# Fused attention and two MLPs on one core: q and k of two heads turned together, split afterwards

## The edit

Both heads of a pair are loaded side by side, so that one [96, 128] transpose turns two heads at once (12 transposes a pair). ScalarE copies the turned q and k to `turned`; GpSimd splits them there, k straight into `k_stack` on the partitions on which its head lies, q into `q_high` and `q_low`. DMAs then move each half to the other 64 partitions (k) or into `q_stack` (q): ten moves a pair. Turns are at the second visit of a step, four visits a pair. For the first pair the split is done by ScalarE and VectorE out of PSUM, and its first four tiles are scored in four products of 64 rows from `q_high`, `q_low` and the native half of `k_stack`. One chunk's early weight splits are spread over more steps.

The core of the diff, without most of the removed lines, which stand above:

```diff
-    QK_LOADS, V_LOADS = 2 * 16, 4 * 16
+    QK_LOADS, V_LOADS = 4 * 16, 4 * 16
+    K_MOVES, Q_HI_MOVES, Q_LO_MOVES = 4 * 16, 3 * 16, (2 * 16, 3 * 16)
+    NSPLIT = 9
+    DIRECT_TILES = 4
     PREP_AT = P
...
-            qk_raw = sb(att, "qk_raw", [NB, 2, 2, 2 * NBT, D])
-            qk_halves = sb(att, "qk_halves", [NB, 2, 2 * NBT, 2 * D])
+            qk_raw = sb(att, "qk_raw", [NB, 2, 2, NBT, 2, D])
+            turned = sb(att, "turned", [P, 2, 2, S])
+            q_high = sb(att, "q_high", [P, S], F32R)
+            q_low = sb(att, "q_low", [P, S], F32R)
...
+        def turn_bank(p, y):
+            bank = (ps_pt[:, 0, :], ps_pt[:, 1, :], ps_o, ps_rem)[y] if p < 2 else ps_rem
+            return bank[:, PREP_AT:PREP_AT + HALF]
         def prep_part(y):
...
+            return y // 2, slice(y % 2 * HALF, (y % 2 + 1) * HALF)
+        def turn_tiles(p):
+            if p == 1:
+                return [(0, 0)] * 4
+            return [(TPP * p - p % 2 - 14 + 2 * y, 1) for y in range(4)]
+        K_PIECES = (slice(0, HALF), slice(HALF, S))
+        Q_PIECES = (slice(0, G1), slice(G1, S))
+        K_HI_PARTS, K_LO_PARTS, Q_HI_PARTS, Q_LO_PARTS = (1, 2), (4, 6), 7, (8, 9)
+        def split_tiles(p):
+            if p == 1:
+                return (0, 0, 0, 0, 2, 2, 4, 4, 6)
+            return [TPP * p - p % 2 + d for d in (-10, -10, -10, -8, -8, -6, -6, -4, -4)]
+        TURNS = [(at, p, y) for p in range(1, NPAIR) for y, at in enumerate(turn_tiles(p))]
+        SPLITS = [(at, p, part) for p in range(1, NPAIR) for part, at in enumerate(split_tiles(p))]
+        def turns_at(b, t):
+            return [(p, y) for at, p, y in TURNS if at == (TPB * b + t - t % 2, t % 2)]
+        def turns_before(b, t):
+            return sum(1 for at, p, y in TURNS if at < (TPB * b + t - t % 2, t % 2))
...
+        def native(head):
+            return slice(D * head, D * head + D)
+        def other(head):
+            return slice(D - D * head, 2 * D - D * head)
+        def q_place(head, cols):
+            if head == 0 or cols.stop <= 4 * P:
+                return cols
+            return slice(cols.start + REM, cols.stop + REM)
+        def q_parts(head, cols):
+            if head == 0 or cols.stop <= 4 * P:
+                return (cols,)
+            return slice(cols.start, 4 * P), slice(4 * P, cols.stop)
...
+            def load_qk(p):
+                par = p % 2
+                if p >= 2:
+                    sp.wait_ge(prep_turned, 4 * (p - 1))
                 for x in range(2):
...
+                    for head in range(2):
+                        sp.dma_start(qk_raw[:, par, x, :, head, :], qk_view[x][p][:, head]
+                                     ).then_inc(qk_loaded[par], 16)
...
+            def move_k(p):
+                for head in range(2):
+                    if p == 0:
+                        sp.wait_ge(first_hi_done, 4)
+                    else:
+                        sp.wait_ge(split_done, NSPLIT * (p - 1) + K_HI_PARTS[head])
+                    sp.dma_start(k_stack[other(head), p % 2, head, 1, :].bitcast(F32),
+                                 k_stack[native(head), p % 2, head, 0, :].bitcast(F32)).then_inc(
+                                     k_moved, 16)
+                for head in range(2):
+                    if p == 0:
+                        sp.wait_ge(first_lo_done, 4)
+                    else:
+                        sp.wait_ge(split_done, NSPLIT * (p - 1) + K_LO_PARTS[head])
+                    sp.dma_start(k_stack[other(head), p % 2, head, 0, :].bitcast(F32),
+                                 k_stack[native(head), p % 2, head, 1, :].bitcast(F32)).then_inc(
+                                     k_moved, 16)
+            def move_q(p):
+                if p == 0:
+                    sp.wait_ge(first_hi_done, 6)
+                else:
+                    sp.wait_ge(split_done, NSPLIT * (p - 1) + Q_HI_PARTS)
+                for head in range(2):
+                    for cols in q_parts(head, slice(0, S)):
+                        sp.dma_start(
+                            q_stack[native(head), p % 2, head, q_place(head, cols)].bitcast(F32),
+                            q_high[native(head), cols].bitcast(F32)).then_inc(q_hi_moved, 16)
+                for piece in range(2):
+                    if p == 0:
+                        sp.wait_ge(first_lo_done, 6)
+                    else:
+                        sp.wait_ge(split_done, NSPLIT * (p - 1) + Q_LO_PARTS[piece])
+                    for head in range(2):
+                        for cols in q_parts(head, Q_PIECES[piece]):
+                            sp.dma_start(
+                                q_stack[other(head), p % 2, head, q_place(head, cols)].bitcast(F32),
+                                q_low[native(head), cols].bitcast(F32)).then_inc(
+                                    q_lo_moved[piece], 16)
...
+            for p in range(NPAIR):
+                move_k(p)
+                if 0 < p < NPAIR - 2:
+                    load_qk(p + 2)
+                move_q(p)
+                load_v(p)
+                if p == 0:
+                    load_qk(2)
+                if p in (0, 1, 6, NPAIR - 3):
+                    load_chunk((0, 1, 6, NPAIR - 3).index(p))
...
+            def split_qk(p, part):
+                done = NSPLIT * (p - 1)
+                raw = turned[:, p % 2]
+                if part < 2:
+                    if part == 0:
+                        pool.wait_ge(prep_copied, 4 * (p - 1) + 2)
+                        if p >= 2:
+                            pool.wait_ge(scores_ready, TPP * (p - 1))
+                    rows = native(part)
+                    nc.gpsimd.tensor_scalar(k_stack[rows, p % 2, part, 0, :], raw[rows, 0, :], 1.0,
+                                            1.0, ALU.mult, ALU.mult).then_inc(split_done, 1)
+                elif part < 6:
+                    head, cols = (part - 2) // 2, K_PIECES[part % 2]
+                    rows = native(head)
+                    pool.wait_ge(split_done, done + K_HI_PARTS[head])
+                    nc.gpsimd.tensor_tensor(k_stack[rows, p % 2, head, 1, cols], raw[rows, 0, cols],
+                                            k_stack[rows, p % 2, head, 0, cols],
+                                            ALU.subtract).then_inc(split_done, 1)
+                elif part == 6:
+                    pool.wait_ge(split_done, done + K_LO_PARTS[1])
+                    pool.wait_ge(prep_copied, 4 * (p - 1) + 4)
+                    pool.wait_ge(q_hi_moved, Q_HI_MOVES * p)
+                    for piece in range(2):
+                        pool.wait_ge(q_lo_moved[piece], Q_LO_MOVES[piece] * p)
+                    if p == 1:
+                        pool.wait_ge(scores_ready, DIRECT_TILES)
+                    nc.gpsimd.tensor_scalar(q_high[:], raw[:, 1, :], 1.0, 1.0, ALU.mult,
+                                            ALU.mult).then_inc(split_done, 1)
+                else:
+                    cols = Q_PIECES[part - 7]
+                    pool.wait_ge(split_done, done + Q_HI_PARTS)
+                    nc.gpsimd.tensor_tensor(q_low[:, cols], raw[:, 1, cols], q_high[:, cols],
+                                            ALU.subtract).then_inc(split_done, 1)
...
+            EARLY_SPLITS = {TPP * p - 3: piece for p, piece in zip(
+                range(1, NPAIR, 2), ((0, 0), (0, 1), (0, 2), (1, 0), (1, 1), (1, 2), (2, 0)))}
             DRAIN_SPLITS = {0: (2, 1), 1: (2, 2), 5: (3, 0), 6: (3, 1), 7: (3, 2)}
             def step(b, j):
                 t0 = 2 * j - LEAD
+                split_before = sum(1 for at, p, part in SPLITS if at < TPB * b + t0)
+                if positive(split_before):
+                    pool.wait_ge(split_done, split_before)
                 for t in (t0 - 2, t0 - 1):
                     if tile_lives(b, t):
                         normalise(b, t)
...
+                for at, p, part in SPLITS:
+                    if at == TPB * b + t0:
+                        if part in (1, 4, 5):
+                            pool.wait_ge(split_done, NSPLIT * (p - 1) + part)
+                            if positive(min(TPB * b + t0, NTILE)):
+                                pool.wait_ge(norm_done, min(TPB * b + t0, NTILE))
+                        split_qk(p, part)
+                if TPB * b + t0 in EARLY_SPLITS:
+                    m, part = EARLY_SPLITS[TPB * b + t0]
                     split_chunk(m, (part,))
...
+            def first_high(y):
+                which, cols = prep_part(y)
+                act.wait_ge(prep_turned, y + 1)
+                src = turn_bank(0, y)
+                if which == 0:
+                    for head in range(2):
+                        rows = native(head)
+                        nc.scalar.activation(k_stack[rows, 0, head, 0, cols], src[rows],
+                                             ACT.Copy).then_inc(first_hi_done, 1)
                 else:
...
```

(205 more changed lines are left out.)

## The program it belongs to

```python
B, H, S, D = 4, 8, 576, 64;  d_model, d_ff = 512, 2048
scores = scale * np.matmul(q, k.transpose(0, 1, 3, 2))
thresh = np.max(scores, axis=-1, keepdims=True) - tau
scores = np.where(scores >= thresh, scores, -1000000000.0)
scores = scores - np.max(scores, axis=-1, keepdims=True)
attn = np.exp(scores); attn = attn / (np.sum(attn, axis=-1, keepdims=True) + 1e-09)
x = np.matmul(attn, v)                      # then (B, S, H * D) -> (2304, 512)
h = x @ w_in                                # MLP 1
g = np.where(h >= 1, h, np.where(h <= -1, 0.0, (h + 1) ** 2 / 4)); x = g @ w_out
h = x @ w_in; out = (h - np.tanh(h)) @ w_out   # MLP 2, other weights
```

## The kernel as it stood

| what | value |
|---|---|
| median of 3 runs (lowest, highest) | 1124.94 us (1123.64, 1124.95) |
| profiled execution: its time, its span | 1123.62 us, 1121.7 us |
| granted TensorE clock | 1.00 |
| busy in the span: PE, PEld | 1095.4 us (98%), 927.2 us (83%) |
| DVE, ACT, POOL | 647.5 us (58%), 428.3 us (38%), 324.2 us (29%) |
| attention's matmuls on PE | scores 672, q and k turns 384, probabilities turned 576 + 80, times v 672: 2384, or 149 a pair |
| chain that ended last | PE 90%, DVE 6%, ACT 2%, issue 1%, DMA 1% |
| chain, by lines of the MLPs | L938 33%, L964 33% |
| moves of k | 32 of 288 KB, 4.0 us from issue to landing |

### Profiler output for the unedited kernel

The page is one execution under the profiler, slowest core; times in us unless marked ns, Lnnn a source line. Parts: engine busy times, 40 slices in busy tenths (PEclk is TensorE's granted clock), DMA queues, the critical chain, the costliest instruction groups (busy, mean ns, idle before and its releaser), DMA issues.

```text
span 1121.7 us, 17096 instructions
## 1 busy us (share of the span) xinstructions
PE 1095.4 (98%) x6128; PEld 927.2 (83%) x6128; DVE 647.5 (58%) x1483; ACT 428.3 (38%) x819; POOL 324.2 (29%) x379
## 2 busy tenths in 40 slices
PE   4999999999999999999999999999999999999998
PEld 4777787778768888888889998988888888899997
DVE  5888888888956554454455578743433433433432
ACT  4888888888834332232233232211111111111111
POOL 4867676767775300000000048440000000000000
PEclk9999999999999999999999999999999999999999
DMA  6443434243234000000000013110010010010101
GB/s 133 98 102 65 97 76 85 65 96 84 52 94 150 1 1 1 1 1 1 1 1 1 1 51 119 57 39 0 1 38 1 1 38 1 1 38 1 29 1 29
DMA packets 92705, 46.18 MB, mean 41 GB/s; under 512 B 58832, under 2 KB 84432, under 8 KB 92624
## 3 DMA queue, kind: packets, MB, share of 16 engines
q1 hardware_dynamic: 92624, 45.10, 16.3%
HBM read 30.93 MB, written 4.72 MB: 32 GB/s over the span
## 4 chain that ended last, share of the span: by engine, by line
PE 90%; DVE 6%; ACT 2%; issue 1%; DMA 1%; SPq 0%; ACTq 0%; DVEq 0%
PE ps_h L938 33%; PE ps_y L964 33%; PE ps_scores L833 8%; PE ps_o L917 8%; PE ps_pt L847 5%; PE ps_rem L804 3%; DVE neg_max L669 1%; DVE act_out L712 1%; DVE g_lo L725 1%; PE ps_rem L852 1%; DVE g_hi L722 1%; ACT mid L562 1%; DVE mid L709 1%; DMA k_stack<-k_stack 0%; ACT q_stack L506 0%
## 5 line engine op out<-in xcount | busy, mean ns | idle before, releaser
L938 PE MATMUL ps_h<-x_halves,w_late 128*128 128x512 f32 (+1 forms) x1440 | 316.0, 368 | 0.0
L938 PEld LDWEIGHTS ps_h<-x_halves,w_late 128*128 128x128 f32 x1440 | 263.7, 188 | 36.2
L565 ACT ACTIVATE act_out<-ps_h 128x512 f32<-128x512 f32 (+1 forms) x80 | 44.5, 556 | 330.8 <-PE ps_h L938 327.6
L964 PE MATMUL ps_y<-g_hi,w_late 128*128 128x512 f32 (+1 forms) x480 | 146.7, 368 | 2.9 <-DVE g_lo L725 2.9
L964 PE MATMUL ps_y<-w_late,g_hi 128*128 128x512 f32 x432 | 142.2, 390 | 0.0
L716 DVE TENSOR_TENSOR act_out<-ps_h,act_out 128x512 f32<-128x512 f32 (+1 forms) x80 | 51.0, 638 | 145.8 <-ACT act_out L565 145.8
L669 DVE TENSOR_REDUCE neg_max<-ps_scores 128x1 f32<-128x576 f32 x144 | 103.3, 753 | 44.2 <-PE ps_scores L833 43.7
L722 DVE CAST g_hi<-act_out 128x512 fp32r<-128x512 f32 (+1 forms) x160 | 74.5, 466 | 90.4 <-PE ps_y L964 87.1
L382 POOL TENSOR_SCALAR prob<-prob,row_inv 128x576 f32<-128x576 f32 x144 | 106.2, 749 | 69.9 <-DVE row_inv L701 66.7
L725 DVE TENSOR_TENSOR g_lo<-act_out,g_hi 128x512 fp32r<-128x512 f32 (+1 forms) x160 | 120.6, 754 | 5.5
L515 ACT ACTIVATE expd<-ps_scores,neg_max 128x576 f32<-128x576 f32 x144 | 102.1, 742 | 45.5 <-DVE neg_max L669 45.5
(11 more groups left out here) (88 smaller groups left out, 1612.8 us busy)
## 6 DMA issues: line engine op xcount, KB each, us to landing
k_stack<-k_stack SPq DMA_DIRECT2D x32, 288.0 KB, 4.0
w_raw<-in_moe_w_in_dram SPq DMA_DIRECT2D x24, 256.0 KB, 2.8
w_raw<-in_moe_w_out_dram SPq DMA_DIRECT2D x24, 256.0 KB, 3.0
out_dram<-xy SPq DMA_DIRECT2D x18, 256.0 KB, 3.0
qk_raw<-in_q_dram SPq DMA_DIRECT2D x15, 288.0 KB, 4.1
qk_raw<-in_k_dram SPq DMA_DIRECT2D x15, 288.0 KB, 4.7
v_keys<-in_v_dram SPq DMA_DIRECT2D x32, 128.0 KB, 2.2
w_raw_late<-in_moe_w_in_dram SPq DMA_DIRECT2D x8, 256.0 KB, 5.3
```

The lines of the kernel that those rows point to most:

```text
L938: last = nc.tensor.matmul(ps_h[:, c % 2, 0:width], w_in_block(w, c, kt), x_halves[:, x, kt, 0:width], start=kt == 0 and (w, x) == (0, 0), ...
L964: last = nc.tensor.matmul(o, stays, moves, start=c == 0 and (w, g) == (0, 0), stop=c == NC - 1 and (w, g) == (1, 0))
```

## Measured

The edit saved 1.3% of the run time.

The kernel takes 1110.87 us after the change (median of 4 runs, 1109.73 to 1111.34) against 1124.95 us before on the same chip: ratio 0.9874, 95% interval 0.9861 to 0.9886, 14.1 us less.

The account below looks back on a forecast made before the run. TensorE was taken to bound from about 40 us on, VectorE and its hand-overs next. 1124.9 less 17 (turns, discounted) and 5 (early start) gave about 1103 us, 1094 to 1120 holding 8 times in 10.

Parts of the forecast that it names:

- The bound: From about 40 us on TensorE sets the pace, 99.26 of 100 us busy, with VectorE behind it at 87.21.
- The price of a turn: In the TensorE-bound stretch, four turns a pair go at 0.40 us each: 22 us over about 14 pairs.
- The discount for VectorE: In that stretch VectorE's 16.2 us a pair plus hand-overs to ScalarE then bind: three quarters counted, 17 us.
- The early start: While attention fills, four tiles score from native partitions without waiting for a move: some 5 us more saved.
- The way to the other side: q's low-half moves queue behind loads, 3 us in each of 15 pairs: 45 us lost, about 1143 us; slower: 0.12.
- Moved bytes: DMA traffic doubles, 576 KB more a pair, some 115 GB/s in all against 83, taken to fit.

## Review

### Why the prediction was right in sign and too large

The main cause of the measured 14.1 us: in the stretch in which TensorE sets the pace, from the step of tile 16 (at 47 us, the end of the second pair) to the first MLP product, it has 55 turns of q and k fewer to do, a turn being three transposes (50 instead of 105; five of the 55 because their work now comes before that step), and this stretch shortened by 14.2 us (266.89 to 252.66). With the dropped transposes made again, and nothing else undone, the stretch took 262.26 us and the kernel 1120.06 us: 9.6 us of the stretch came back.

- **The bound.** TensorE was named, and rightly: 39.82 of 40 us busy after the change, and in that stretch its list of waits has 2.4 us for ScalarE's copies and nothing else.
- **The price of a turn: the term that was mis-sized.** The sum took 0.40 us a turn from the chain and had 22 us for 56 of them. That row is right for the turn and wrong for its removal. The chain before, and then the chain after, at the same place behind `ps_o`:

```profile
168.99 1.45 PE ps_o L917 x12
170.44 0.40 PE ps_rem L804 x3
170.83 0.88 PE ps_pt L847 x8
```

```profile
213.47 1.45 PE ps_o L1055 x12
214.92 1.02 PE ps_pt L988 x8
```

  Whichever group comes behind `ps_o` is longer there: without the turn the eight transposes of probabilities take 1.02 us instead of 0.88. The net price by these rows is 0.26 us, 14.3 us for 55 turns. The runs bear it out where TensorE is held by nothing else: with the turns made twice, a turn cost 0.23 to 0.27 us in five of the nine steps that repeat every two pairs. On the average it was 0.21 us, and 0.19 us by the run of the kernel before with one transpose instead of three at the first visits of a step (1119.50 us): in some steps the time went into holds that the list of waits does not show, in the first of these runs VectorE's. At 0.25 us, 55 turns are 13.8 us of the 14.2. The waits for ScalarE at the shared bank became 0.4 us shorter (1.7 us for a copy of q before, 1.3 us for a copy of probabilities after), and holds by VectorE took back 1.8 us. So the terms come to 12.4 us, and some 2 us of the stretch are put to no cause by these runs.
- **The discount for VectorE.** A quarter was taken off because VectorE would bind next. It rose to 37.03 of 40 us, and TensorE's list of waits in the stretch does not name it. It did hold TensorE, in pieces too short for that list: at 114.76 us a score product starts just after the mask for which it waits has ended (114.70 us), its group of eight takes 1.49 us for 1.31, and over the stretch the spacing of the score products sums to 1.8 us more than before. That is a third of the 5 us taken off. The 17 us that remained came out near the measured 14.2 us mostly for the wrong reason: the turn was cheaper, and the engine behind it too slow only by 1.8 us.
- **The early start: the step that failed.** "Some 5 us more" were counted for scoring four tiles without a move. They came (first scores at 9.54 us for 14.46), were still 4.43 us at tile 8 and were lost before tile 16, which starts 0.45 us later than before. The prediction took the head start for a gain at the end and did not follow the second pair (pair 1), whose k and q must be turned, split and moved in the first 28 us. TensorE stood still for 4.56 us for pair 1's low half of q: it was split by 24.43 us, its move was issued from 29.46 us, behind four loads of a later pair and three moves of q's high half. With the moves issued ahead of those loads the wait fell to 0.61 us and the kernel took 1106.98 us, 3.9 us less; with the first weights later too, 1106.03 us. By the traces tile 16 then comes 2.73 and 3.19 us earlier than before, so about 3 of the expected 5 us were to be had.
- **The way to the other side.** It was described as q's low half waiting behind the loads, 3 us in each of 15 pairs. The mechanism occurred, but only once: from 47 us on no wait for a move is left in TensorE's list. What held the move was SP's order of issue: the four loads and three moves ahead of it took SP from 23.56 to 29.41 us. The Trainium skill, "DMA: Bandwidth & Descriptors", section "Anatomy of one DMA — SWDGE (gpsimd) path", says that a wait on a semaphore happens on the issuing sequencer, before a transfer is dispatched. Here the issuing itself, and not such a wait, held a piece that was ready at 24.43 us until 29.46 us.
- **Moved bytes.** About 115 GB/s was forecast to fit, and once TensorE sets the pace it did: 119 GB/s at a DMA share of 0.54 (from 20 to 30 us, while the second pair is prepared, the share was 1.15). The splits on GpSimd cost 6.7 us a pair for 6.1.

### What to carry to other kernels

Price the removal of a group of instructions by the distance between its neighbours, read on both sides: a part of its duration may belong to the switch from what stands before it, and stays. An average over all steps mixes those in which the removed work was paid with those in which it hid a wait, so read the price step by step. A head start is worth only what survives to the stage that is bound, so follow the next unit's whole preparation, the order of the issuing queue among it. Where one engine issues loads for later and moves for now, issue the moves first.

### What the hardware showed unasked

TensorE's clock fell in the wait for pair 1. Windows after the change (start and end, length, then busy us and instructions of PE, PEld, DVE, ACT and POOL, then the granted clock, the DMA share and GB/s):

```profile
28.20:32.70 4.50, 0.00 (x0) 0.02 (x1) 0.75 (x1) 0.74 (x1) 3.30 (x5) 0.72 0.78 147
32.70:36.10 3.40, 3.38 (x16) 3.39 (x17) 2.05 (x6) 1.25 (x3) 0.00 (x0) 0.50 0.48 107
```

After standing idle it ran at 0.50, the level of 1.2 GHz: eight transposes of probabilities took 1.91 us there and 1.04 us at 24.54 us. The wait thus cost more than its own length, about 0.9 us in that one group. The Trainium skill, "TensorE: Matmul & The Clock Gate", "Part 1: The HAM clock gate (the "warmup" mystery)", has the clock at half when the engine has been idle and activity release it; the trace agrees, at 0.50. But the recorded clock does not show every such stretch: in the run with q's moves first, the same eight transposes took 1.91 us at 22.21 us, behind an idle time of 1.99 us and eight score products, and the granted clock from 20.1 to 24.5 us is given as 1.00.

Transposes that follow each other are cheap: the mean duration listed for one of 96 columns is near 250 ns (252 ns for the 258 of them between 80 and 280 us before), but three more of them lengthened a step in which nothing else was waited for by only 0.23 to 0.27 us in all.
